# Output tiles of the second MLP's later chunks by seven block products in place of eight

## The edit

Of the second MLP, the pairs 26 to 39 but 33 (seven in the second chunk, six in the third; `seven(r)`) make their output by seven products. The activation of a pair is a block matrix of 2 x 2 (two halves of 384 tokens, two blocks of 128 features), the weights of 2 x 2 (two blocks of features, two halves of 256 columns). A product has three token tiles of three matmuls with 256 columns, 21 tiles a pair. Three products (`P1`, `P6` and two tiles of `P5`) add up in `ps_y` over a chunk's pairs (`STAYS`); the others go in nine units per pair through two banks in turn, and VectorE adds each to rows of X that are free by then (`stream`). GpSimd makes the four sums of the activation's blocks and their low parts (`u_sums`), ScalarE the high parts, VectorE the low parts of the three plain blocks (`ua_to_lo`). The sums of the weights' blocks are made once, during the first chunk, on GpSimd (four differences and a low part for each pair) and ScalarE (a high part), stored, and read back for every pair: 1 MB more of reads (`fetch_t`). At a chunk's end the seven products are combined, by GpSimd in the main. The pairs 33, 40 and 41 still make plain output tiles. ScalarE now makes exp and then relu(1 - e), and VectorE subtracts that from max(h, 0); before, VectorE made min(e, 1) - 1 and then the sum. The last chunk's output tiles are all taken out of `ps_y` by VectorE, before by ScalarE and VectorE in turn. `kept` is one buffer in place of two.

```diff
+        SEVEN = PAIRS1 + NP2
+        P1, P2, P3, P4, P5, P6, P7 = range(1, 8)
+        UA11, UA12, UA22, US1, US2, US3, US4 = range(7)
+        WB11, WB21, WB22, WT1, WT2, WT3, WT4 = range(7)
+        FACTORS = {P1: (UA11, WB11), P2: (UA12, WB21), P3: (US4, WB22), P4: (UA22, WT4), P5: (US1, WT1),
+                   P6: (US2, WT2), P7: (US3, WT3)}
+        EARLY7 = ((P2, 0), (P1, 0), (P2, 1), (P1, 1), (P2, 2), (P1, 2))
+        LATE7 = ((P3, 0), (P3, 1), (P5, 0), (P3, 2), (P5, 1), (P4, 0), (P4, 1), (P6, 0), (P4, 2), (P5, 2), (P6, 1),
+                 (P6, 2), (P7, 0), (P7, 1), (P7, 2))
+        TILES7 = EARLY7 + LATE7
+        UNITS = ((P2, 0, 1), (P2, 2, 2), (P3, 0, 1), (P3, 2, 2), (P4, 0, 1), (P4, 2, 2), (P5, 2, 2), (P7, 0, 1),
+                 (P7, 2, 2))
+        NU = len(UNITS)
+        STAYS = {P1: 0, P6: 3 * OH, P5: 6 * OH}
+        OPENS = ((P1, 0), (P1, 2), (P6, 1), (P5, 0))
+        ROW_OF = {P2: 0, P3: 1, P4: 2, P7: 3}
+        T_AT = {WT1: (0, 0), WT4: (0, 1), WT2: (1, 0), WT3: (1, 1)}
+        T_LAST = ((P5, 2), (P7, 2))
+        UA_ORDER = (UA12, UA22, UA11)
+        UA_LO_ORDER = (UA12, UA11, UA22)
...
+        LAST_BANK = (0, 3, 4, 5, 1, 2)
+        THROUGH = SEVEN + NP2 - 1
+        def seven(r):
+            return SEVEN <= r < FPAIRS - 2 and r != THROUGH
...
+        def u_full(r, x):
+            if x >= US1:
+                return val[:, :, :].rearrange("p f t -> p (f t)")[:, (x - US1) * HC:(x - US1 + 1) * HC]
+            return u_quarter(r, *{UA11: (0, 0), UA12: (0, 1), UA22: (1, 1)}[x])
+        def u_factor(r, x, part):
+            if x >= US2:
+                return us_flat[2 * (r % 2) + part][:, x - US2, :]
+            f, i = {UA11: (0, 0), UA12: (1, 0), UA22: (1, 1), US1: (0, 1)}[x]
+            return (u_hi, u_lo)[part][r % 2][:, f, i * HC:(i + 1) * HC]
+        def o_factor(r, x, part):
+            if x >= WT1:
+                half, i = T_AT[x]
+                return Wt[:, half, part, i, :]
+            f, j = {WB11: (0, 0), WB21: (1, 0), WB22: (1, 1)}[x]
+            return Wo[r % 2][:, part, f, j * OH:(j + 1) * OH]
...
+            def u_sums(r):
+                if not seven(r):
+                    return
+                k = sevens(r)
+                gp.wait_ge(u_done, 2 * r + 2)
+                if k == 0:
+                    at_least(gp, t_split, NP2)
+                else:
+                    at_least(gp, us_lo_done, 4 * k)
+                gp.tensor_tensor(u_full(r, US1), u_quarter(r, 1, 0), u_quarter(r, 1, 1), ALU.add).then_inc(us_summed, 1)
+                gp.tensor_tensor(u_full(r, US3), u_quarter(r, 0, 0), u_quarter(r, 1, 0), ALU.subtract).then_inc(us_summed, 1)
+                gp.wait_ge(us_summed, 4 * k + 1)
+                gp.tensor_tensor(u_full(r, US2), u_full(r, US1), u_quarter(r, 0, 0), ALU.subtract).then_inc(us_summed, 1)
+                gp.wait_ge(us_summed, 4 * k + 3)
+                gp.tensor_tensor(u_full(r, US4), u_quarter(r, 0, 1), u_full(r, US2), ALU.subtract).then_inc(us_summed, 1)
+                if k == 1:
+                    at_least(gp, y_free, 32)
+                for i, x in enumerate(US_ORDER):
+                    gp.wait_ge(us_hi_done, 4 * k + i + 1)
+                    gp.tensor_tensor(u_factor(r, x, 1), u_full(r, x), u_factor(r, x, 0).bitcast(FP32), ALU.subtract)\
+                        .then_inc(us_lo_done, 1)
...
+            def mix_last():
+                c, n, end = NCH - 1, 6, unit_no(FPAIRS - 2, 0)
+                gp.wait_ge(stay_copied, 2 * c)
+                at_least(gp, streamed, unit_no(last7(c), 2))
+                add_rows(y_row(c, 0), y_row(c, 0), p1_sb())
+                gp.wait_ge(stay_added, c)
+                at_least(gp, streamed, end - 2)
+                add_rows(p5_sb(c), p5_sb(c), u2_sb())
+                gp.wait_ge(y_mixed, n + 2)
+                add_rows(y_row(c, 1), y_row(c, 1), p5_sb(c))
+                gp.wait_ge(streamed, end)
+                add_rows(y_row(c, 2), y_row(c, 2), y_row(c, 3))
+                gp.wait_ge(y_mixed, n + 4)
...
+            def out7(r, p, t):
+                u, w = FACTORS[p]
+                k, c = sevens(r), chunk_of(r)
+                at_least(pe, wo_in[r % 2], 16 * out_fetched_by(r))
+                if w >= WT1:
+                    at_least(pe, wt_in[T_AT[w][0]], 16 * (k + 1))
+                if u >= US1:
+                    at_least(pe, us_lo_done, 4 * k + US_ORDER.index(u) + 1)
+                else:
+                    at_least(pe, ua_lo_done, 3 * k + UA_LO_ORDER.index(u) + 1)
+                if p in STAYS and (p, t) != (P5, 2):
+                    to = stays(p, t, t + 1)
+                    opens = first_in_chunk(r) and (p, t) in OPENS
+                    closes = r == last7(c)
+                    if first_in_chunk(r) and k == 0:
+                        for b in range(4):
+                            at_least(pe, y2_sb[b], 1)
+                    elif first_in_chunk(r):
+                        at_least(pe, stay_copied, 2)
+                        at_least(pe, stay_added, 1)
+                else:
+                    j = next(j for j, (q, t0, t1) in enumerate(UNITS) if q == p and t0 <= t <= t1)
+                    n, t0 = unit_no(r, j), UNITS[j][1]
+                    at = (4 + n % 2) * BANK + (t - t0) * OH
+                    to, opens, closes = ps_y[:, at:at + OH], t == t0, True
+                    if n < 2:
+                        at_least(pe, y2_sb[4 + n], 1)
+                    else:
+                        at_least(pe, streamed, n - 1)
+                for j, (a, b) in enumerate(((0, 0), (0, 1), (1, 0))):
+                    last = pe.matmul(to, u_factor(r, u, a)[:, t * P:(t + 1) * P], o_factor(r, w, b),
+                                     start=opens and j == 0, stop=closes and j == 2, skip_group_check=True)
+                last.then_inc(out_done, 1)
...
+            def out_through(t):
+                r = THROUGH
+                n = unit_no(r, t)
+                at_least(pe, streamed, n - 1)
+                for f in (1, 0):
+                    last = out_tile(r, f, t, ps_y[:, (4 + n % 2) * BANK:(5 + n % 2) * BANK], f == 1, f == 0)
+                last.then_inc(out_done, 1)
+            def out_last(r, f, t):
+                b = LAST_BANK[t]
+                if b == 0:
+                    at_least(pe, stay_copied, 4)
+                elif b == 3:
+                    at_least(pe, stay_copied, 3)
+                elif b in (4, 5):
+                    at_least(pe, streamed, unit_no(FPAIRS - 2, 0))
+                else:
+                    at_least(pe, stay_added, 2)
+                out_tile(r, f, t, ps_y[:, b * BANK:(b + 1) * BANK], r == FPAIRS - 2 and f == 1, r == FPAIRS - 1 and f == 0)\
+                    .then_inc(out_done, 1)
...
+                elif r > 0:
+                    act.wait_ge(u_lo_done, u_at(r - 1, 0))
                 at_least(act, x_split, 7 * (x_of[m] + 1))
-                act.activation(act_row(r, f), hidden_row(m, f), ACT.Sigmoid if r < PAIRS1 else ACT.Exp)\
-                    .then_inc(sig_done, 1)
+                if r < PAIRS1:
+                    act.activation(act_row(r, f), hidden_row(m, f), ACT.Sigmoid).then_inc(sig_done, 1)
+                    return
+                act.activation(act_row(r, f), hidden_row(m, f), ACT.Exp).then_inc(em_done, 1)
+                act.wait_ge(em_done, 2 * (r - PAIRS1) + (1 if f == 1 else 2))
+                act.activation(act_row(r, f), act_row(r, f), ACT.Relu, bias=1.0, scale=-1.0).then_inc(sig_done, 1)
...
+            def ua_to_hi(r, x):
+                if not seven(r):
+                    return
+                act.wait_ge(u_done, 2 * r + (2 if x == UA11 else 1))
+                at_least(act, out_done, outs_before(r - 1))
+                act.activation(u_factor(r, x, 0), u_full(r, x), ACT.Copy).then_inc(ua_hi_done, 1)
+            def us_to_hi(r, x):
+                if not seven(r):
+                    return
+                at_least(act, out_done, outs_before(r - 1))
+                if r < SEVEN + 2:
+                    at_least(act, w_split, 2 * NP1 + NP2)
+                    at_least(act, wo_split, NP1 + NP2)
+                    at_least(act, t_split, NP2)
+                act.wait_ge(us_summed, 4 * sevens(r) + US_ORDER.index(x) + 1)
+                act.activation(u_factor(r, x, 0), u_full(r, x), ACT.Copy).then_inc(us_hi_done, 1)
...
+            def ua_to_lo(r, x):
+                dve.wait_ge(ua_hi_done, 3 * sevens(r) + UA_ORDER.index(x) + 1)
+                dve.tensor_tensor(u_factor(r, x, 1), u_full(r, x), u_factor(r, x, 0).bitcast(FP32), ALU.subtract)\
+                    .then_inc(ua_lo_done, 1)
+            def stream(r, j):
+                if r == THROUGH and j < TT:
+                    t = j
+                    dve.wait_ge(out_done, outs_before(r) + t + 1)
+                    if t >= 3:
+                        at_least(dve, y_mixed, 1)
+                    i, at, b = t // 3, t % 3 * OH, (4 + unit_no(r, t) % 2) * BANK
```

(205 more changed lines are left out.)

198 lines of the change are left out of this document (165 added, 33 removed).

## The program it belongs to

```python
x = attn_out.transpose(0, 2, 1, 3).reshape(2304, 512)
g = x @ w_gate                                   # 512 x 1536
x = (g / (1 + exp(-g)) * (x @ w_val)) @ w_out    # 1536 x 512
h = x @ w_in                                     # 512 x 2048
g = where(h > 0, h, exp(minimum(h, 0)) - 1)
return g @ w_out2                                # 2048 x 512
```

## The kernel as it stood

| what | before |
|---|---|
| median of 3 runs | 1009.48 us (1008.0 to 1011.1) |
| the profiled execution's own time | 1009.69 us |
| its span in the trace | 1007.9 us |
| granted TensorE clock | 0.998 |
| busy over the span: TensorE, VectorE, ScalarE, GpSimd | 994.4, 667.1, 466.4, 267.8 us |
| busy from 700 to 850 us: the same | 150.0, 91.8, 53.0, 11.5 us |
| chain that ended last | TensorE 75% of the span; hidden products 41%, output tiles of the second MLP 20% |
| DMA | 201.33 MB, mean 200 GB/s |

### Its profile

How to read it: one execution, slowest core, us unless ns; L and a number is a source line. 1 busy time by engine, 2 the same in 40 slices (tenths; PEclk the granted TensorE clock), 3 DMA queues, 4 the chain that set the end, 5 groups by cost and what they waited for, 6 DMA issues and landing times.

```text
span 1007.9 us, 15152 instructions
## 1 busy us (share of the span) xinstructions
PE 994.4 (99%) x5742; PEld 922.8 (92%) x5742; DVE 667.1 (66%) x1062; ACT 466.4 (46%) x965; POOL 267.8 (27%) x262
## 2 busy tenths in 40 slices
PE   8999999989999999999999999999999999999998
PEld 7999999888999999999999999989988998889887
DVE  7888888869887744446544458788766555654453
ACT  6999999854433432114231126534443223333232
POOL 3677588865630000000000041234100100000000
PEclk9999999999999999999999999999999999999999
DMA  6455555538869585555555543767777555465532
GB/s 148 119 120 129 118 126 124 172 108 327 325 251 339 201 327 224 194 188 209 219 209 188 188 178 137 251 249 248 258 277 251 189 184 201 158 251 195 185 121 104
DMA packets 95575, 201.33 MB, mean 200 GB/s; under 512 B 62096, under 2 KB 72336, under 8 KB 82576
## 3 DMA queue, kind: packets, MB, share of 16 engines
q1 hardware_dynamic: 94448, 200.11, 57.1%
q10 hardware_dynamic: 1056, 0.26, 0.1%
HBM read 139.46 MB, written 56.17 MB: 194 GB/s over the span
## 4 chain that ended last, share of the span: by engine, by line
PE 75%; DVE 0%; issue 0%
PE ps_h L1050 41%; PE ps_y L1096 20%; PE ps_y L1077 14%; DVE X L1761 0%; DVE Wh L1556 0%; DVE y_sb L1780 0%; DVE kept L1524 0%
## 5 line engine op out<-in xcount | busy, mean ns | idle before, releaser
L1050 PE MATMUL ps_h<-xs_hi,Wh 128*128 128x384 f32 x1680 | 432.7, 338 | 4.2 <-DVE X L1543 1.8
L1050 PEld LDWEIGHTS ps_h<-xs_hi,Wh 128*128 128x128 f32 x1680 | 303.8, 188 | 28.6 <-DVE X L1543 2.5
L1096 PE MATMUL ps_y<-Wo,u_hi 128*128 128x512 f32 x576 | 179.1, 392 | 0.0
L1050 PE MATMUL ps_h<-xs_lo_t,Wh 128*128 128x384 f32 x480 | 161.8, 337 | 0.0
L1077 PE MATMUL ps_y<-u_hi,Wo 128*128 128x512 f32 (+1 forms) x576 | 143.8, 336 | 0.0
L1323 ACT ACTIVATE X<-X 128x768 f32<-128x768 f32 x84 | 70.8, 843 | 151.3 <-DVE X L1539 115.7
L1050 PE MATMUL ps_h<-xs_lo_b,Wh 128*128 128x384 f32 x360 | 121.0, 336 | 0.0
L1295 ACT ACTIVATE kept<-ps_h 128x384 f32<-128x384 f32 x60 | 29.0, 484 | 195.6 <-PE ps_h L1050 195.6
L1096 PEld LDWEIGHTS ps_y<-Wo,u_hi 128*128 128x128 f32 x576 | 105.8, 188 | 12.0
L1096 PE MATMUL ps_y<-Wo,u_lo 128*128 128x512 f32 x288 | 114.2, 397 | 0.0
L1077 PEld LDWEIGHTS ps_y<-u_hi,Wo 128*128 128x128 f32 x576 | 101.1, 188 | 7.0 <-issue 0.2
(11 more groups left out here) (102 smaller groups left out, 1668.8 us busy)
## 6 DMA issues: line engine op xcount, KB each, us to landing
Wh<-wh_kept SPq DMA_DIRECT2D x40, 1792.0 KB, 7.3
wh_kept<-Wh SPq DMA_DIRECT2D x19, 1792.0 KB, 9.3
Wo<-wo_kept SPq DMA_DIRECT2D x28, 1024.0 KB, 5.5
wo_kept<-Wo SPq DMA_DIRECT2D x14, 1024.0 KB, 6.6
raw<-in_moe_w_out SPq DMA_DIRECT2D x14, 512.0 KB, 4.2
o_sum<-o_both SPq DMA_DIRECT2D x32, 144.0 KB, 2.5
rcp_cols<-rcp_rows SPq DMA_DIRECT2D x32, 144.0 KB, 3.3
k_nat<-in_k SPq DMA_DIRECT2D x32, 128.0 KB, 2.6
```

The costliest lines, as they stand in the source:

```text
L1050: last = pe.matmul(bank(m, b), slot[:, part, w, kt, :], moving, start=first and kt == 0 and j == 0, stop=kt == 1 and j == 2, skip_group_ch ...
L1096: last = pe.matmul(ps_y[:, t * BANK:(t + 1) * BANK], u[r % 2][:, f, toks], slot[:, part, f, :], start=first_in_chunk(r) and f == 1 and j == 0,
```

## On the chip

Run time stayed within half a per cent, down by 0.22%.

| | before | after |
|---|---|---|
| median of 16 runs | 1009.47 us | 1006.95 us (1005.45 to 1008.36) |
| span of the profiled execution | 1007.9 us | 1004.2 us |
| busy TensorE, VectorE, ScalarE, GpSimd | 994.4, 667.1, 466.4, 267.8 us | 985.3, 727.2, 532.6, 470.6 us |

The kernel is faster by 2.5 us: the ratio is 0.9978, with a 95% interval of 0.997 to 0.9985. The prediction was 9.5 us.

What follows compares the result with a forecast made beforehand. TensorE was taken to bound the second MLP: about 12 us less of its work, minus 2 to 3 us at chunk ends and a few tenths for the last addition, gave 1000.0 us, range 995.5 to 1007.5.

Steps and rivals of the forecast that it cites:

- TensorE's own work: Second MLP output tiles: about 8.3 us a pair becomes about 7.3, so 0.95 us x 13 pairs removes about 12 us.
- By the order written each bank is drained before it is needed again: Two streaming banks: VectorE's additions free them and could hold TensorE up, but were claimed to empty each in time.
- forecast 11.3: VectorE's estimated work in a second-MLP pair of about 14.3 us: 11.3 us, near 80%.
- The durations of VectorE's operations: VectorE in a new pair: activation's last step 2 x 1.04 us, three low parts of 384 columns about 0.5 us each.
- a contention: New pairs: GpSimd's sums 30% longer beside busy VectorE, third product waits over 1 us, about 1014 us; slower had chance 0.10.
- as estimated (8 to 10): GpSimd's four sums and four low parts a pair: 8 to 10 us after the activation, leaving 2 us before the late product.
- Where a chunk ends, 2 to 3 us: Chunk ends: five more low parts of X on VectorE and the change of banks cost 2 to 3 us.
- The last addition costs a few tenths: End of the kernel: the last addition was claimed to cost a few tenths of a us.

## Review

### Why the prediction was right in direction and wrong in size

The forecast was 1000.0 us, 9.5 us faster; measured were 1006.95 us, 2.5 us faster, inside the range given (995.5 to 1007.5) and far from its middle. The main cause is that GpSimd's work stretched a low part on VectorE from 0.55 to 1.34 us, in front of the addition that empties a bank TensorE waits for: 0.73 us in each of seven pairs.

**TensorE's own work: right.** The forecast took 0.34 us for three matmuls of 256 columns and 0.70 us for three of 512, so 0.95 us less in each of 13 pairs, 12 us in all. The two prices as written would give 12 x 0.70 - 21 x 0.34 = 1.3 us a pair and 16 us in all; the sum went by 8.3 and 7.3 us a pair instead, and the measurement is on its side. After the change three matmuls of 256 columns took 0.35 us, also in a row of nine, and a pair without waits 14.79 us where it had been 15.69: 0.90 us x 13 = 11.7 us. Clock and weight loads took nothing back there; from 700 to 850 us the granted clock was 1.00.

**"By the order written each bank is drained before it is needed again": this step failed, and it is the main cause.** TensorE waited 0.49 us in seven pairs and 1.21 us in an eighth for VectorE to empty the bank of the seventh product, before the next pair's second product. A pair with that wait took 15.52 us, 0.73 us longer. In front of the emptying VectorE made the low part of one block of the activation (A22), and that took 1.34 us in place of 0.55, because GpSimd was making its own low parts at that moment. Two edits, each alone, removed the wait from these seven pairs, which then took 14.79 to 14.80 us. With the bank emptied ahead of that low part the kernel took 1002.84 us. With VectorE's order kept, and GpSimd's low parts cut to 32 of 384 columns from the third of the pairs on, it took 1003.12 us. By its ratio of 0.9978 the changed kernel would take 1006.6 us on that chip, so the wait was worth 3.5 to 4 us of the 7 us by which the forecast missed; the profiled spans say about the same, 1004.2 against 1000.3 and 999.8 us. In the pairs themselves it was 5.1 us, but 0.9 us of that was lost again after pair 41's last addition, in both runs (19.3 to 19.4 us to the end, and 18.4 in the changed kernel). It was not too much work on VectorE altogether: with the activation's minimum put back on it, VectorE was busy for 12.4 us in some pairs, and these took 14.79 us, while in the changed kernel it was busy for 12.0 us (forecast 11.3) in pairs of 15.52.

**The durations of VectorE's operations: too short, and this is where the step came from.** The forecast priced a low part of 384 columns at about 0.5 us and the activation's last step at 1.04 us. In the kernel after they took 0.877 and 1.291 us in the mean of the second MLP (L2156 and L2309; L1118 is GpSimd's low parts and L2189 VectorE's additions out of the banks):

```profile
L2309 DVE SCALAR_TENSOR_TENSOR X<-X 128x768 f32<-128x768 f32 x46 | 59.1, 1291 | 3.6 <-ACT X L1702 3.3
...
L1118 POOL TENSOR_TENSOR us<-val,us 128x384 fp32r<-128x384 f32 x39 | 47.4, 1242 | 0.0
...
L2156 DVE TENSOR_TENSOR u_lo<-X,u_hi 128x384 fp32r<-128x384 f32 x39 | 34.2, 877 | 0.0
...
L2189 DVE TENSOR_TENSOR X<-ps_y,X 128x512 f32<-128x512 f32 x44 | 30.2, 687 | 26.0 <-PE ps_y L1421 25.7
```

The additions out of PSUM kept their undisturbed 0.69 us, near the estimate. The forecast did name a contention, but on the wrong side: it let a busy VectorE slow GpSimd's sums and hold up the third product. GpSimd's sums took 1.0 to 1.2 us each and its eight operations of a pair 9.0 us, as estimated (8 to 10), and TensorE never waited for them; it was GpSimd that slowed VectorE. The page GPSIMD Engine Reference of the Trainium skill, section 1 (Specifications), says that GpSimd's SBUF interfaces are shared with VectorE and that there is contention with VectorE instructions that have two SBUF inputs or run in a two-port mode. The traces agree: 0.55 became 1.34 us for an operation with two SBUF inputs, and one with an input from PSUM stayed at 0.69 us. The page VectorE: DVE Perf Modes of the Trainium skill, in its section on the TRN2 errata, gives (N + 151) / 0.96 ns for an fp32 tensor_tensor, checked there at 512 and 2048 columns; worked out for 384 columns that is an estimate of 557 ns. The undisturbed low parts agree, with 0.55 us.

**Where a chunk ends, 2 to 3 us: about right.** The first pair with the new tiles lost 0.7 us to a late low part. The last pair of the second chunk took 16.76 us and not 14.8, so 2.0 us. Its low parts too were stretched (1.37 and 0.90 us), and with GpSimd's low parts cut it took 15.82 us; but then a pair two later took 0.9 us more, and with the bank emptied first this pair took 17.13. So how the loss at the border divides stays open.

**"The last addition costs a few tenths": too little.** From the last matmul's end to the end of the span it was 4.1 us and 3.2 before, so 0.9 us. All six last additions are now VectorE's, and the last stores leave in 1632 packets and not in 864, for the same 1.57 MB; which of the two it was, was not tried. The first chunk, with the weights' sums that the forecast's sum left out, lost 0.3 us; what in it cost that was not tried.

**ScalarE's new minimum: a part that earns its place.** The forecast counted it only as one pass of VectorE fewer. With the minimum put back on VectorE the kernel took 1018.19 us, 11.6 us more than the change as it is and 9.4 more than the kernel before: without this part the change would have been a loss. It cost nothing in the seven steady pairs, which took 14.79 to 15.14 us where the change as it is took 15.52. It cost in three pairs about the second chunk's end (3.9 us), in one pair of the first chunk (2.6 us), in one of the third (1.0 us) and in the tail (4.0 us), where the minimum took up to 2.19 us beside GpSimd and where, after a wait of 2.05 us, TensorE's granted clock was 0.50 for 2.5 us (about 1.6 us of the 4.0).

How the 11.7 us went, in the profiled executions: the changed kernel gained 3.4 us from pair 25 to the last matmul, so 8.3 were lost: 5.1 in seven steady pairs with the wait (0.73 each), 2.0 at the end of the second chunk, 0.7 in the first new pair, 0.3 in pair 36 (14.77 us, and 14.44 with the bank emptied first); 0.2 is not placed. Then 0.9 went in the last additions and stores. Ahead of pair 25 there was a lead of 1.2 us, so that the spans differ by 1.2 + 3.4 - 0.9 = 3.7 us. That lead arose at the start of the first MLP, in work that the change leaves as it was; so of the 3.7 us only 2.5 came from the stretch of the new output tiles, and the rest was luck in these two executions.

### What to carry to other kernels

When work is given to GpSimd, price VectorE's operations with two SBUF inputs at their time beside a busy GpSimd, not at their mean in the old profile, and look at which of them stands in front of an operation that frees a buffer for TensorE. Put what frees a buffer first in an in-order engine's list and what is needed only a pair later behind it: that alone was worth 3.8 us here (1006.6 to 1002.84), more than the whole change had brought. A sum of busy times (here near 80% of a pair) says neither that an engine keeps up nor that it doesn't: with 1.1 us more of VectorE's work in each pair the kernel took 11.6 us longer, at chunk ends, in single pairs and in the tail, and in the steady pairs nothing was lost.

### What the runs showed that was not expected

- VectorE's low part of 384 columns took 0.55, 0.86 or 1.34 us in the pairs with the wait, by the moment at which it met GpSimd's low parts, and the same moments came back in all seven. Pair 37 of the changed kernel escaped the wait, with its instructions the same as the others' and its low parts 0.78, 1.09 and 0.60 us. There A22's low part began at 919.64 us, about where one of GpSimd's three (918.49 to 922.08 us, so a new one near 919.7) ended, and took 0.60 us:

```profile
919.16 0.56 DVE L1974 TENSOR_TENSOR X<-ps_h,kept 128x384 f32<-128x384 f32 x1 [0.22 <-PE ps_h L1339]
919.64 0.60 DVE L2156 TENSOR_TENSOR u_lo<-X,u_hi 128x384 fp32r<-128x384 f32 x1
920.16 0.68 DVE L2189 TENSOR_TENSOR X<-ps_y,X 128x512 f32<-128x512 f32 x1
```

- The wait that is listed with 0.49 us cost 0.73 us: the tile started at 812.68 us, 0.65 us after the time at which the stream would have gone on (811.86 + 0.17 us, by the pace of the 384-column matmuls before it), and its first two matmuls took 0.47 us where such a pair takes 0.40.
- A two-input operation of 768 columns on VectorE (0.95 us undisturbed) took up to 2.60 us beside GpSimd in the changed kernel's tail, 2.7 times as long:

```profile
989.75 2.60 DVE L2309 SCALAR_TENSOR_TENSOR X<-X 128x768 f32<-128x768 f32 x1
```

- All four profiled executions of changed kernels were already 1.3 to 2.0 us ahead of the kernel before at the end of the first MLP, where none of the new output tiles runs. Of the changed kernel's 1.6 us, 1.4 arose between 202 and 216 us, at the first MLP's start. There TensorE waited for VectorE's last addition of a pair out of `ps_h`, 1.79 us in the kernel before and 1.34 us after, and in the kernel before its granted clock then was 0.54 for 3.7 us, near the lower of its two levels (1.2 GHz of 2.4). Busy times from 213.5 to 217.2 us, before and after:

```profile
213.50:217.20 3.70, 3.67 (x12) 3.68 (x13) 1.79 (x3) 0.00 (x0) 3.38 (x4) 0.54 0.51 112
213.50:217.20 3.70, 3.70 (x24) 3.70 (x23) 2.88 (x4) 1.92 (x4) 3.46 (x3) 1.00 0.25 55
```

- The other three changed kernels waited 0.98 to 1.59 us there and kept a clock of 1.00. Seven further executions of the kernel before had a mean clock of 1.0 and not 0.998, so this loss need not stand in its median; why the wait differs was not tried.
